# An attention-and-MLP kernel whose program up to the end of unit 0 is written out as one list of operations per engine

## The chip, the cores and the metric

One core of a Trainium2 chip runs the program. The metric is the device time of one execution in microseconds (us). Of the kernel before there are three timed runs, and one profiled execution of its own.

## The reference

Three stages follow one another on 4 x 768 = 3072 tokens. The first is a recurrence per head (8 heads, 48 channels) with a complex decay, of which only the real part is read; the two others are two-layer networks, with softplus and with ELU.

```
mag = sqrt(a_re^2 + a_im^2);  scale = min(mag, 0.999) / (mag + 1e-6);  a = (a_re + i a_im) * scale
S[t] = a[t] * S[t-1] + outer(k[t], v[t])          (S complex, 48 x 48 per head)
y[t] = q[t] . Re S[t]
x = y as [3072, 384]
x = softplus(x @ w_in) @ w_out                     (384 -> 2048 -> 384)
out = elu(x @ w2_in) @ w2_out                      (384 -> 2048 -> 384)
```

## The kernel before

The recurrence is computed by chunks of 128 steps. The decays are turned into running sums of log magnitude and of phase (in turns), q and k are multiplied by exp(+sum), exp(-sum) and by the cosine and sine of the phase, and then a chunk is a masked product of q and k with v, plus q times a state carried from chunk to chunk.

Work units: 24 chunks `c` of 128 tokens; three chunks are a unit `u` of 384 tokens (`NU` = 8 units). The preparation ("prep") of q and k runs in passes: unit 0 is prepared in three passes 0, 1, 2 of 128 tokens (tiles 128x384), each later unit `u` in one pass `u + 2` of 384 tokens (tiles 128x1152). Pass `n` has 23 VectorE operations (`DVE_OPS`: r t s sq sgn h1 h2 mc, the scans pscan and lscan, wrap1 wrap2 pcarry, clamp lcarry least bad, the products qd kd qc qs kc ks) and 13 ScalarE operations (`ACT_OPS`). Two sets of tables are loaded into ScalarE in turn (`table`, L590): one with exp and log, one with arctan and sine.

After the prep the four products are turned into `qT` and `kT` (96 partitions, head by head) by DMAs inside the chip: `turn_q` on SyncE's queue (L360) for qc and qs, `turn_k` on GpSimd's (L563) for kc and ks, three DMAs for each part and pass. `qT` and `kT` exist once, so a unit may be turned only when the last chunk of the unit before it has been read.

On TensorE a chunk is six items: S0, S1 (masked by VectorE into `prob`, L871), T0, T1 (transposes of k, copied by ScalarE into `k2`, L662), Y (the output, copied to `xh` by ScalarE, L671, and its low half `xl` made by VectorE, L877) and G (the new state, added by VectorE). They share two PSUM banks in a fixed order (`BANKED`), so an item waits until the item two before it has been emptied.

A network step `g` (16 for a unit, `FT` = 16) is `hidden(g)` (H, nine products of 384 columns into `hps`) and `project(g)` (P, nine products into `acc`). In between ScalarE makes softplus in three operations (L680, L682, L684), VectorE adds (L898), rounds (`gh`, L907) and subtracts (`gl`, L912). Every number is split into a high and a low half, and so are the weights: 16 pieces, each loaded by SyncE into one of six slots of `stage`, rounded by ScalarE (L706) and subtracted by VectorE (L919). H of unit 0 needs the pieces one after another, and H(0) needs all three chunks of unit 0.

All engines work in order. What stands where is decided in three ways. Up to the first network step the order is that of the loops in each engine's block: VectorE and ScalarE go through groups of operations, each group for the three passes, with weight pieces between the groups; SyncE and GpSimd issue their turning DMAs part by part, each for the three passes. From step 0 on, the prep operations and the chunk items of later units are put at steps by the tables `PREP_START`, `CHUNK_START`, `PREP_DVE`, `PREP_ACT` and `ITEMS` (a start and a scale in steps for each unit), and `queue_times` sorts what SyncE and GpSimd issue. Operations of unit 1's prep whose place is before step 0 are `FIRST_DVE` and `FIRST_ACT`, which go between the chunks of unit 0. `warm_up(48)` on TensorE multiplies weights into `hps[0]` 48 times once the first products of pass 0 are there (L1086); nothing reads these products. GpSimd also reduces a flag per pass (`check`) and, if it were set, would compute a chunk in another way (`general`; with this data the flag is not set and the branch is skipped).

After unit 7's step 15 the second network runs over six tiles of 512 tokens.

Of the kernel before, what the change touches and what calls it, by code (L numbers as in the profile page):

```python
# [56 lines left out]
ACT_OPS = ["abs_re", "ln_re", "inv_re", "sq_re", "sq_im", "atan", "ln_w", "inv_mag", "ln_eps", "exp_up", "exp_down", "abs_turn", "trig"]  # L57
# [56 lines left out]
def prep_times(offsets, after=-1.0):  # L114
# [35 lines left out]
def queue_times():  # L150

    times = []
    for u in range(1, NU):
        start, scale = PREP_START.get(u, (FT * (u - 2), 1.0))
        times += [(start + scale * PREP_DVE[part] + 0.5, ("turn", u, part)) for part in PARTS]
        if u > 1:
            times.append((start + scale * PREP_DVE["bad"] + 0.3, ("check", u)))
# [1003 lines left out]
```

## Time and profile before

| | us |
|---|---|
| median of three runs (1074.56 to 1075.66) | 1074.73 |
| the profiled execution, its own time | 1075.25 |
| its span, first to last instruction | 1073.1 |
| PE busy (TensorE products) | 962.4 (90%) |
| DVE busy (VectorE) | 641.8 (60%) |
| ACT busy (ScalarE) | 558.2 (52%) |
| first product of chunk 0 | at 66.7 |
| first hidden product | at 104.7 |
| first product of chunk 3 (unit 1) | at 155.1 |
| end of P(15), the last of unit 0 | at 206.1 |

Busy time counts an engine's instructions; products are pipelined, so a busy PE isn't PE at its peak. "Granted clock" is the share of full speed that TensorE was given: 1.00 is 2.4 GHz, 0.50 is 1.2 GHz. Times "at" are from the start of the span.

### The profile page before, as it was taken

To read this page: it belongs to the slowest core of one execution; us is meant where nothing else is said; L and a number is where in the kernel's file an instruction comes from. 1 tells how busy PE (TensorE), PEld (TensorE's weight loads), DVE (VectorE), ACT (ScalarE), POOL (GpSimd) and SP (SyncE) were. 2 spreads that over 40 slices of the span, in tenths; PEclk is the share of its full clock that TensorE was granted. 3 is DMA by queue.
4 is the path that set the end of the run, shared out by engine and by line. 5 is a ranking of instruction groups with operands and counts; after the bars stand their busy time and mean duration, and the time that the engine had idled before them with its cause. 6 is when DMAs were issued, how large, how long until landed. Compare 5 with 4: busy or idle time off the path is not lost.

```text
span 1073.1 us, 16251 instructions
## 1 busy us (share of the span) xinstructions
PE 962.4 (90%) x6352; PEld 873.3 (81%) x6352; DVE 641.8 (60%) x1084; ACT 558.2 (52%) x893; POOL 36.8 (3%) x76
## 2 busy tenths in 40 slices
PE   0068669969999999999999999999999999999998
PEld 0067658869889999999999999888888888888886
DVE  6825767768687787877874467534545344444433
ACT  8425654675776856768664377433333333333332
POOL 0120010000100101001010000000000000000000
PEclk9976889989999999999999999999999999999999
DMA  7471082171550915509053044100101010010000
GB/s 252 146 134 39 39 133 63 32 150 48 71 147 22 167 41 77 149 11 164 10 73 59 1 140 148 52 1 20 40 1 59 1 58 2 1 59 1 30 0 30
DMA packets 35681, 71.67 MB, mean 67 GB/s; under 512 B 4208, under 2 KB 20720, under 8 KB 35568
## 3 DMA queue, kind: packets, MB, share of 16 engines
q1 hardware_dynamic: 32304, 60.90, 22.0%
q0 software_dynamic: 3264, 9.44, 6.6%
q8 instruction: 50, 0.82, 0.3%
q14 instruction: 63, 0.52, 0.2%
HBM read 42.01 MB, written 9.44 MB: 48 GB/s over the span
## 4 chain that ended last, share of the span: by engine, by line
PE 73%; DVE 9%; DMA 8%; ACT 5%; issue 3%; POOL 1%; SPq 0%; ACTq 0%; DVEq 0%; POOLq 0%
PE acc L1074 10%; PE hps L1054 10%; PE acc L1076 10%; PE acc L1075 10%; PE hps L1056 10%; PE hps L1055 10%; DMA kT<-kq 7%; PE aps L1005 5%; PE aps L1034 4%; PE aps L1027 2%; PE aps L1009 1%; POOL kT L563 1%; ACT L590 1%; DVE t_b L809 1%; DMA stage<-w_in_dram 1%
## 5 line engine op out<-in xcount | busy, mean ns | idle before, releaser
L691 ACT ACTIVATE sp<-hps 128x512 f32<-128x512 f32 x96 | 57.5, 599 | 224.1 <-PE hps L1056 224.1
L898 DVE SCALAR_TENSOR_TENSOR sp<-hps,sp 128x384 f32<-128x384 f32 (+1 forms) x224 | 136.2, 608 | 49.7 <-ACT sp L684 40.6
L909 DVE TENSOR_SCALAR gh<-sp 128x512 fp32r<-128x512 f32 x96 | 41.0, 427 | 202.9 <-PE acc L1076 202.9
L1074 PE MATMUL acc<-gh,wb_h 128*128 128x384 f32 x384 | 134.8, 351 | 3.0 <-DVE gl L912 2.3
L1076 PE MATMUL acc<-gh,wb_l 128*128 128x384 f32 x384 | 129.2, 337 | 0.0
L1075 PE MATMUL acc<-gl,wb_h 128*128 128x384 f32 x384 | 129.1, 336 | 0.0
L1074 PE MATMUL acc<-gh,wa_h 128*128 128x512 f32 x288 | 112.0, 389 | 0.0
L1075 PE MATMUL acc<-gl,wa_h 128*128 128x512 f32 x288 | 112.0, 389 | 0.0
L1076 PE MATMUL acc<-gh,wa_l 128*128 128x512 f32 x288 | 112.0, 389 | 0.0
L680 ACT ACTIVATE sp<-hps 128x384 f32<-128x384 f32 x128 | 62.5, 488 | 58.8 <-PE hps L1056 58.4
L907 DVE CAST gh<-sp 128x384 fp32r<-128x384 f32 x128 | 45.5, 356 | 79.1 <-PE acc L1076 78.4
L1005 PE MATMUL aps<-qT,kT 96*128 96x128 f32 x384 | 59.5, 307 | 36.2 <-DMA kT<-kq 27.0
L1005 PEld LDWEIGHTS aps<-qT,kT 96*128 96x128 f32 x384 | 56.4, 219 | 39.5 <-issue 29.1
L1054 PE MATMUL hps<-xh_even,wa_h 128*128 128x384 f32 x192 | 69.2, 360 | 11.0 <-DVE sp L898 9.0
L1074 PEld LDWEIGHTS acc<-gh,wb_h 128*128 128x128 f32 x384 | 72.7, 189 | 6.4 <-issue 4.7
L912 DVE TENSOR_TENSOR gl<-sp,gh 128x384 fp32r<-128x384 f32 x128 | 71.5, 558 | 4.4
L1075 PEld LDWEIGHTS acc<-gl,wb_h 128*128 128x128 f32 x384 | 72.7, 189 | 0.1
L1076 PEld LDWEIGHTS acc<-gh,wb_l 128*128 128x128 f32 x384 | 72.4, 188 | 0.0
L682 ACT ACTIVATE sp<-sp 128x384 f32<-128x384 f32 x128 | 67.3, 526 | 4.1
L684 ACT ACTIVATE sp<-sp 128x384 f32<-128x384 f32 x128 | 67.2, 525 | 4.0
L1054 PE MATMUL hps<-xh_odd,wa_h 128*128 128x384 f32 x192 | 67.4, 351 | 1.6 <-DVE xl_odd L877 1.6
L914 DVE SCALAR_TENSOR_TENSOR gl<-sp,gh 128x512 fp32r<-128x512 f32 x96 | 66.5, 692 | 3.3
(133 smaller groups left out, 2043.0 us busy)
## 6 DMA issues: line engine op xcount, KB each, us to landing
stage<-w_in_dram SPq DMA_DIRECT2D x16, 384.0 KB, 3.8
stage<-w_out_dram SPq DMA_DIRECT2D x16, 384.0 KB, 3.4
vs<-v_in_dram SPq DMA_DIRECT2D x24, 224.0 KB, 2.6
qq<-qT_in_dram SPq DMA_DIRECT2D x8, 576.0 KB, 4.0
kq<-kT_in_dram SPq DMA_DIRECT2D x8, 576.0 KB, 5.1
y<-y_sb SPq DMA_DIRECT2D x24, 192.0 KB, 6.7
x_in<-y SPq DMA_DIRECT2D x6, 768.0 KB, 5.2
out_dram<-y_sb SPq DMA_DIRECT2D x18, 256.0 KB, 2.3
```

The lines of the kernel that those rows point to most:

```text
L682: A(e, e, ACT.Exp, scale=-1.0).then_inc(sp_step, 1)
L684: A(e, e, ACT.Ln, bias=1.0).then_inc(sp_step, 1)
L898: V.scalar_tensor_tensor(whole, hps[g % 3][:, 0:width(u)], 0.0, whole, ALU.max, ALU.add).then_inc(g_sum, 1)
L912: V.tensor_tensor(lo, whole, hi.bitcast(F32), ALU.subtract).then_inc(g_lo, 1)
L914: V.scalar_tensor_tensor(lo, whole, -1.0, hi.bitcast(F32), ALU.add, ALU.subtract).then_inc(g_lo, 1)
L1005: last = MM(ps[:, h * P:(h + 1) * P], kT[0:D2, i * HG + h, at_time(c)], qT[0:D2, i * HG + h, at_time(c)], start=True, stop=True)
L1054: MM(ps, w_h[:, f, kk, :], x_h[:, kk, :], start=kk == 0, stop=False)
L1055: MM(ps, w_h[:, f, kk, :], x_l[:, kk, :], start=False, stop=False)
L1056: last = MM(ps, w_l[:, f, kk, :], x_h[:, kk, :], start=False, stop=kk == KT - 1)
L1074: MM(ps, w_h[:, f, d, :], gh[:, g % 2, 0:n], start=f == 0, stop=False)
L1075: MM(ps, w_h[:, f, d, :], gl[:, g % 2, 0:n], start=False, stop=False)
L1076: last = MM(ps, w_l[:, f, d, :], gh[:, g % 2, 0:n], start=False, stop=f == FT - 1)
```

## The change

Five lists of names take the place of the loops before step 16, one for each engine (`FIRST_PE`, `FIRST_DVE`, `FIRST_ACT`, `FIRST_SP`, `FIRST_POOL`); each engine goes through its own list and then enters its step loop at step 16. A name is an operation and its pass, chunk or step; `W` is the next weight piece, `TRIG` and `EXP` are table loads, `sp1` to `sp3` the three parts of softplus. The lists cover chunks 0 to 5, H(0) to H(18), P(0) to P(15), the prep of units 0 and 1 and most of that of unit 2, and all weight pieces. Since the order within a pass may now differ, waits count places in the order of that pass (`DVE_ORDER`, `ACT_ORDER`).

Apart from the order: `warm_up(48)` is gone. The ScalarE operation `trig` becomes two, `cos` and `sin`. `exp_down` writes over its input `y` instead of `z`, `kd` reads `y`, and so `abs_turn`, which overwrites `y`, now waits for `kd`. `split_g` becomes `split_hi` and `split_lo`. Some waits are added (`h2` on `h1`, `load_a` on the squares of ScalarE, `xl` of unit 1 on the weight pieces). The tables for the units from 2 on have other starts and scales.

```diff
-PREP_START = {1: (-9.0, 1.0), 2: (6.0, 0.85), 3: (19.5, 0.9), 4: (33.5, 0.95)}
-CHUNK_START = {1: (7.0, 2.1), 2: (21.0, 2.8), 3: (36.0, 3.1), 4: (51.0, 3.4)}
+PREP_START = {2: (4.0, 0.45), 3: (19.0, 0.7), 4: (32.0, 0.75), 5: (47.0, 0.95)}
+CHUNK_START = {2: (20.0, 2.4), 3: (32.5, 3.5), 4: (48.5, 3.5), 5: (65.5, 3.6)}
...
+FIRST_DVE = """
+sq.0 r.0 t.0 mc.0 s.0 r.1 t.1 lscan.0 s.1 sgn.0 clamp.0 h1.0 lcarry.0 least.0 bad.0 h2.0 sq.1 pscan.0 sq.2 mc.1 sgn.1 wrap1.0 qd.0
+wrap2.0 r.2 pcarry.0 t.2 kd.0 h1.1 s.2 mc.2 lscan.1 h2.1 kc.0 sgn.2 qc.0 ks.0 pscan.1 clamp.1 qs.0 h1.2 wrap1.1 lcarry.1 least.1
+bad.1 wrap2.1 h2.2 qd.1 pcarry.1 kd.1 lscan.2 pscan.2 clamp.2 kc.1 lcarry.2 least.2 bad.2 qc.1 W wrap1.2 S0.0 S1.0 flag.0 qs.1
+ks.1 wrap2.2 qd.2 pcarry.2 kd.2 W kc.2 Y0.0 G0.0 ks.2 qc.2 W qs.2 W S0.1 S1.1 flag.1 W r.3 sq.3 t.3 mc.3 Y0.1 s.3 G0.1 W S0.2
+flag.2 sgn.3 S1.2 h1.3 h2.3 lscan.3 Y0.2 pscan.3 clamp.3 wrap1.3 add.0 lcarry.3 least.3 bad.3 hi.0 W add.1 wrap2.3 lo.0 pcarry.3
+hi.1 add.2 kd.3 lo.1 W hi.2 add.3 lo.2 qd.3 add.4 hi.3 W lo.3 kc.3 hi.4 ks.3 lo.4 qc.3 add.5 qs.3 hi.5 add.6 W hi.6 lo.5 W G0.2
+add.7 W lo.6 W hi.7 r.4 lo.7 sq.4 add.8 S0.3 flag.3 W S1.3 hi.8 t.4 add.9 W mc.4 lo.8 W s.4 Y0.3 add.10 hi.9 add.11 lo.9 hi.10
+lo.10 G0.3 S0.4 lscan.4 sgn.4 S1.4 hi.11 h1.4 lo.11 h2.4 add.12 Y0.4 hi.12 pscan.4 G0.4 lo.12 clamp.4 S0.5 S1.5 wrap1.4 lcarry.4
+least.4 bad.4 wrap2.4 add.13 Y0.5 add.14 hi.13 pcarry.4 hi.14 lo.13 kd.4 lo.14 add.15 add.16 hi.15 lo.15 hi.16 lo.16 kc.4 ks.4
+add.17
+""".split()
+
+FIRST_ACT = """
+abs_re.0 sq_re.0 ln_re.0 sq_im.0 inv_re.0 abs_re.1 ln_w.0 ln_re.1 inv_re.1 inv_mag.0 ln_eps.0 TRIG atan.0 sq_re.2 sq_re.1 sq_im.2
+atan.1 sq_im.1 abs_re.2 EXP ln_w.1 ln_re.2 exp_up.0 ln_w.2 inv_re.2 exp_down.0 inv_mag.1 ln_eps.1 abs_turn.0 TRIG cos.0 atan.2 W
+sin.0 W W EXP inv_mag.2 exp_up.1 exp_down.1 W ln_eps.2 abs_turn.1 TRIG cos.1 EXP exp_up.2 exp_down.2 TRIG sin.1 T0.0 T1.0 W
+abs_turn.2 cos.2 Y0.0 sin.2 abs_re.3 EXP ln_re.3 inv_re.3 sq_im.3 T0.1 sq_re.3 T1.1 ln_w.3 Y0.1 W TRIG atan.3 EXP inv_mag.3 T0.2
+ln_eps.3 W T1.2 Y0.2 W W sp1.0 sp2.0 sp3.0 sp1.1 sp2.1 exp_up.3 sp3.1 sp1.2 sp2.2 exp_down.3 sp3.2 sp1.3 sp2.3 W sp3.3 abs_turn.3
+sp1.4 sp2.4 sp3.4 TRIG cos.3 sp1.5 sin.3 EXP sp2.5 sp3.5 abs_re.4 sp1.6 sp2.6 sp3.6 sp1.7 ln_re.4 W sp2.7 W sp3.7 W inv_re.4
+sq_re.4 sp1.8 sq_im.4 sp2.8 sp3.8 W sp1.9 sp2.9 ln_w.4 sp3.9 W T0.3 sp1.10 T1.3 sp2.10 W sp3.10 sp1.11 sp2.11 Y0.3 sp3.11
+inv_mag.4 sp1.12 ln_eps.4 sp2.12 TRIG atan.4 EXP sp3.12 sp1.13 T0.4 Y0.4 sp2.13 sp3.13 sp1.14 T1.4 sp2.14 sp3.14 exp_up.4
+exp_down.4 Y0.5 sp1.15 sp2.15 sp3.15 sp1.16 sp2.16 sp3.16 abs_turn.4 TRIG cos.4 sin.4 sp1.17 EXP sp2.17 sp3.17
+""".split()
+
+FIRST_PE = """
+S0.0 S1.0 T0.0 T1.0 Y0.0 G0.0 S0.1 S1.1 T0.1 T1.1 Y0.1 G0.1 S0.2 S1.2 T0.2 T1.2 Y0.2 H.0 H.1 H.2 H.3 H.4 P.0 H.5 G0.2 P.1 P.2 H.6
+P.3 H.7 P.4 H.8 H.9 P.5 H.10 P.6 S0.3 P.7 S1.3 H.11 T0.3 T1.3 Y0.3 G0.3 H.12 P.8 S0.4 H.13 S1.4 P.9 T0.4 P.10 T1.4 Y0.4 H.14 P.11
+G0.4 S0.5 S1.5 P.12 Y0.5 H.15 H.16 P.13 P.14 P.15 H.17 H.18
+""".split()
+
+FIRST_SP = """
+W qk.0 W const v.0 v.1 v.2 W W a.1 W qc.0 qs.0 qc.1 W qs.1 general.0 v.3 qc.2 W qs.2 general.1 qk.1 W v.4 W a.2 general.2 W W W W
+W v.5 qc.3 W qs.3 qk.2 W general.3 v.6 general.4 v.7 general.5 v.8
+""".split()
+
+FIRST_POOL = """
+check.0 ks.0 kc.0 check.1 kc.1 check.2 general.0 ks.1 kc.2 ks.2 general.1 general.2 check.3 kc.3 ks.3 general.3 general.4
+general.5
+""".split()
...
+def after_first(times, first):
+    return [(max(at, float(FT)), what) for at, what in times if len(what) == 3 or f"{what[0]}.{what[1] + CH - 1}" not in first]
+DVE_AT = slots_per_step(after_first(DVE_PREP, FIRST_DVE) + DVE_CHUNK, 3)
+ACT_AT = slots_per_step(after_first(ACT_PREP, FIRST_ACT) + ACT_CHUNK, 2)
...
             def load_a(u):
...
+                for n in passes_of(u - 1):
+                    dma.wait_ge(act_prep[n], max(act_n("sq_re", n), act_n("sq_im", n)))
+                    dma.wait_ge(prep[n], dve_n("sgn", n))
...
                 elif what == "exp_down":
+                    acted("exp_up")
                     done("bad")
-                    last = A(z, y, ACT.Exp, scale=-1.0)
+                    last = A(y, y, ACT.Exp, scale=-1.0)
                 elif what == "abs_turn":
-                    acted("exp_down")
+                    done("kd")
+                    done("pcarry")
                     last = A(y, x, ACT.Abs)
+                elif what == "cos":
                     acted("abs_turn")
+                    last = A(y, y, ACT.Sin, scale=-TWO_PI, bias=half_pi[:, 0:1])
...
+                elif what in DVE_OPS or what == "flag":
+                    prepare(what, int(at[0]))
+                elif what in ("add", "hi", "lo"):
+                    {"add": add, "hi": split_hi, "lo": split_lo}[what](int(at[0]), int(at[0]) // FT)
+                else:
+                    evacuate(what[0], int(at[0]), int(what[1]))
+            for step in range(FT, STEPS1 + STEPS2):
...
-            def warm_up(n):
-
-                pe.wait_ge(w_hi, 1)
-                pe.wait_ge(prep[0], dve_n("ks"))
-                for i in range(n):
-                    MM(hps[0][:, 0:TU], wa_h[:, i % 2, 0, :], wa_h[:, 0, :, :].rearrange("p k n -> p (k n)"), start=True, stop=True)
-
-            warm_up(48)
             pe.wait_ge(const_loaded, 48)
+            for name in FIRST_PE:
+                what, at = name.split(".")
+                if what == "H":
+                    hidden(int(at), lambda at: None)
+                elif what == "P":
+                    project(int(at), lambda at: None)
+                else:
+                    attention(what[0], int(at), int(what[1]))
+            for step in range(FT, STEPS1 + STEPS2):
```

## Rows read from the trace of the kernel before

**Rows 1.** Waits of PE: engine, line, releaser; us in total, times, longest

```profile
PE hps L1086 <- DVE kq L861: 52.3, 1, 52.3
PE aps L1005 <- DMA kT<-kq: 27.0, 6, 8.8
PE hps L1054 <- DVE sp L898: 9.0, 2, 8.6
```

**Rows 2.** Busy time by stretch: engines (instructions), granted clock, DMA share, GB/s

```profile
66.70:104.60 37.90, 29.92 (x279) 26.64 (x280) 17.55 (x21) 16.80 (x21) 1.05 (x2) 0.61 0.20 60
104.60:155.05 50.45, 30.86 (x157) 28.79 (x155) 37.47 (x56) 34.57 (x50) 3.66 (x7) 0.86 0.48 76
155.05:206.10 51.05, 47.82 (x450) 45.39 (x451) 33.23 (x56) 26.63 (x40) 0.38 (x1) 0.94 0.19 61
206.10:1073.10 867.00, 843.86 (x5423) 762.80 (x5421) 512.20 (x856) 446.06 (x728) 20.99 (x41) 0.99 0.26 57
```

**Rows 3.** The same view, at the places where the clock changes

```profile
104.60:109.70 5.10, 5.06 (x31) 4.74 (x29) 4.78 (x6) 2.31 (x3) 0.00 (x0) 1.00 0.74 248
118.20:123.30 5.10, 5.03 (x16) 5.03 (x17) 4.10 (x10) 5.00 (x8) 0.00 (x0) 0.50 0.00 0
...
155.00:161.00 6.00, 5.90 (x24) 5.93 (x25) 1.34 (x3) 1.94 (x2) 0.00 (x0) 0.50 0.58 197
231.50:236.20 4.70, 4.70 (x17) 4.70 (x18) 2.42 (x3) 0.83 (x1) 0.00 (x0) 0.50 0.74 249
```

**Rows 4.** Timeline of PE: start, us, what [idle before, releaser]

```profile
52.32 9.93 PE L1086 MATMUL hps<-wa_h 128*128 128x384 f32 x48 [52.32 <-DVE kq L861]
66.72 3.75 PE L1005 MATMUL aps<-qT,kT 96*128 96x128 f32 x16 [4.47 <-DMA kT<-kq]
...
104.71 0.42 PE L1054 MATMUL hps<-xh_even,wa_h 128*128 128x384 f32 x1
...
155.10 2.05 PE L1005 MATMUL aps<-qT,kT 96*128 96x128 f32 x8 [8.32 <-DMA kT<-kq]
...
206.12 0.33 PE L1054 MATMUL hps<-xh_odd,wa_h 128*128 128x384 f32 x1
```

**Rows 5.** Timeline of ScalarE at the start

```profile
4.59 0.52 ACT L605 ACTIVATE t_d<-re 128x384 f32<-128x384 f32 x1 [2.57 <-DMA im<-aT_im_dram]
...
14.49 1.28 ACT L590 ACT_TABLE_LOAD   x1
15.79 1.35 ACT L626 ACTIVATE t_b<-t_d 128x384 f32<-128x384 f32 x3
```

**Rows 6.** Timeline of VectorE: a last product of chunk 0 and of unit 1

```profile
50.56 0.56 DVE L854 TENSOR_TENSOR qq<-qq,t_b 128x384 f32<-128x384 f32 x1
...
139.55 1.35 DVE L861 TENSOR_TENSOR kq<-kq,t_b 128x1152 f32<-128x1152 f32 x1
```

**Rows 7.** VectorE by shape: busy us, mean ns of one, idle before

```profile
L912 DVE TENSOR_TENSOR gl<-sp,gh 128x384 fp32r<-128x384 f32 x128 | 71.5, 558 | 4.4
...
L919 DVE TENSOR_TENSOR wa_l<-stage,wa_h 128x768 fp32r<-128x768 f32 x16 | 15.2, 948 | 0.6 <-ACT wa_h L706 0.6
L816 DVE TENSOR_TENSOR_SCAN t_d<-t_d,l_carry,t_a 128x384 f32<-128x384 f32 x12 | 11.3, 997 | 0.0
...
L844 DVE TENSOR_TENSOR qq<-qq,t_a 128x1152 f32<-128x1152 f32 x7 | 9.5, 1351 | 0.0
```

**Rows 8.** Timeline of SyncE: an issue

```profile
7.20 0.46 SPq L432 DMA_DIRECT2D sides<-sides_dram  x1
```

**Rows 9.** DMA issues up to 240: KB each, median us to landing

```profile
qT<-qq SPq DMA_DIRECT2D x6, 192.0 KB, 7.7
kT<-kq POOLq DMA_DIRECT2D x6, 192.0 KB, 12.3
...
qT<-qq SPq DMA_DIRECT2D x9, 64.0 KB, 5.4
...
sides<-sides_dram SPq DMA_DIRECT2D x1, 192.0 KB, 7.3
```

More of the change, by code:

```diff
@@ L56 @@
            "least", "bad", "qd", "kd", "qc", "qs", "kc", "ks"]
-ACT_OPS = ["abs_re", "ln_re", "inv_re", "sq_re", "sq_im", "atan", "ln_w", "inv_mag", "ln_eps", "exp_up", "exp_down", "abs_turn", "trig"]
+ACT_OPS = ["abs_re", "ln_re", "inv_re", "sq_re", "sq_im", "atan", "ln_w", "inv_mag", "ln_eps", "exp_up", "exp_down", "abs_turn", "cos", "sin"]
 def pass_of(c):
@@ L111, in slots_per_step, with prep_times @@
     return table
[L114 removed]
+def prep_times(offsets):
     times = []
@@ new lines, with order_by_pass @@
+""".split()
[7 more added lines that the diff above has]
+ACT_AT = slots_per_step(after_first(ACT_PREP, FIRST_ACT) + ACT_CHUNK, 2)
+def order_by_pass(first, table, ops):
+    names = [name.split(".") for name in first if name.split(".")[0] in ops]
+    order = {n: [what for what, at in names if int(at) == n] for n in range(len(PASSES))}
+    for key in sorted(table):
+        for what, *at in table[key]:
+            if len(at) == 1 and what in ops:
+                order[at[0] + CH - 1].append(what)
+    assert all(sorted(done) == sorted(ops) for done in order.values())
+    return order
@@ L168, in queue_times @@
     times.append((X2_AT - 5.0, ("load_x2", 0)))
-    return [what for at, what in sorted(times, key=lambda x: x[0]) if at >= 0]
+    done = [f"{what}.{n}" for what, n in ((name.split(".") + [0])[:2] for name in FIRST_SP + FIRST_POOL)]
+    names = {"turn": lambda u, part: f"{part}.{u + CH - 1}", "load_a": lambda u: f"a.{u}", "load_qk": lambda u: f"qk.{u}",
+             "check": lambda u: f"check.{u + CH - 1}"}
+    return [what for _, what in sorted(times, key=lambda x: x[0]) if what[0] not in names or names[what[0]](*what[1:]) not in done]
 def v_column(h, part):
@@ L622, in prepare @@
                 elif what == "atan":
-                    if load:
-                        table(TRIG)
                     done("s")
@@ L746, in _ @@
                         if len(at) == 1:
+                            if what in ("atan", "cos"):
+                                table(TRIG)
                             prepare(what, at[0] + CH - 1)
+                            if what in ("atan", "sin"):
+                                table(EXP_LOG)
                         else:
@@ L750, in _ @@
                     if slot == 0 and step + 2 < STEPS1:
-                        softplus(step + 2, (step + 2) // FT)
+                        for part in range(1, 4):
+                            softplus(step + 2, (step + 2) // FT, part)
                     elif slot == 0 and step + 2 < STEPS1 + STEPS2:
@@ L762, in _ @@
                     split_x2(u + 1 - NU)
-                rest = next(pieces, None) if u == 0 else None
-                if rest is not None:
-                    split(rest, weight_parts, w_loaded, w_hi)
             move_acc(NU + NZ - 1)
@@ L974, in _ @@
                     split_x2(u + 1 - NU)
-                rest = next(pieces, None) if u == 0 else None
-                if rest is not None:
-                    split(rest, weight_parts, w_hi, w_lo)
         @block.tensor
```

236 lines of the change are left out of this document (103 added, 133 removed).

## The prediction

> **What bounds the kernel now.** I read the stages first. From 206.1 to the end TensorE is busy 843.9 of 867.0 us at a granted clock of 0.99, so no order of the other engines can win much there. Up to 206.1 it is another kernel: nothing runs on PE until 52.3, from 66.7 to 104.6 the clock is 0.61, from 104.6 to 155.05 PE is busy for 30.9 of 50.5 us, and only from 155.05 on is it busy for 47.8 of 51.05 [rows 2]. PE's waits say who is late: 52.3 us for the first products of the prep, 27.0 us in six waits for the turned k (4.5, 8.3 and 8.8 at the first chunks of units 0, 1 and 2, the rest at later units) and 9.0 us in two for the added softplus [rows 1]. The last of these stands behind unit 1's scans on VectorE. So the start is bound by the order of the queues, not by the amount of work: the prep is done part by part for all three passes, and chunk 0's last products come at 50.6 to 52.1 [rows 6] though most of the work ahead of them belongs to chunks 1 and 2.
>
> The change touches this start and the tables of units 2 to 5. I follow four marks: S0 of chunk 0 (66.7 now), H(0) (104.7), S0 of chunk 3 (155.1) and the end of P(15) with H(18) (206.1) [rows 4]. Work after the last mark is the same in both kernels.
>
> **Prices.** In a full queue VectorE starts an operation 0.08 us before the last one ends. So the mean durations [rows 7] give spacings of 0.47 for a 128x384 operation with two inputs, 0.87 for a weight piece, 1.27 for a 128x1152 product and 2.7 for the three scans of a later unit. For unit 0 I use 0.47, 0.34 (one input), 1.25 (three scans in a row with the sync between them) and 0.15 (the small ones), and 0.32 for `gh`. These last four are my estimates from the spacing of neighbours of the rows shown.
>
> **Mark 1, S0 of chunk 0.** ScalarE's list has 11 operations before the first TRIG. They start at 4.6 [rows 5] and take about 0.5 each: 10.1; the load 1.3, `atan.0`: 11.9. VectorE comes to `h2.0` at about 14, where it needs the constants, issued to 7.66 and landing 7.3 after the issue: 14.5 [rows 8, 9]. From `h2.0` to `qs.0` the list holds 15 two-input operations, 6 one-input ones, 3 scan groups and a small one: 7.05 + 2.04 + 3.75 + 0.15 = 13.0, so `qs.0` is ready at 27.5. Beside it ScalarE must deliver `exp_down.0` (two table loads and some 14 operations after 10: about 18.5), `cos.0` after `kd.0` and a third load (22.9) and `sin.0` behind `atan.2` and a weight piece (24.6); none is later than VectorE's own place for its reader. SyncE issues `a.1`, a weight piece, `qc.0` and `qs.0` from about 24.5 on and ends near 29.9; with 5.4 to landing [rows 9] S0 can start at 35.3. It gains 31.4.
>
> The split by passes costs ScalarE four more table loads (eight for unit 0 where there were four), three of the eight on the way to `sin.0`. The row shows 1.28 us of load and the next operation 1.30 after its start [rows 5], and this price is in the sum.
> The Trainium skill (ScalarE: Activation LUTs, section "What ACT_TABLE_LOAD costs") puts a switch at about 2.66 us, drain included. By that price `sin.0` would come some 4 us later and mark 1 at about 37; the trace disagrees, and I go by the trace.
>
> **The clock.** The 48 unread products of the old list did not help: they end at 62.3 [rows 4], and chunk 0 to 2 still ran at 0.61 [rows 2]. Taking them away costs nothing that the rows show. Their removal is worth nothing either, since PE was waiting.
> The Trainium skill (TensorE: Matmul & The Clock Gate, "Part 1: The HAM clock gate") has the clock throttled by default and released by activity, which speaks against removing products ahead of real work; by it chunk 0 starts at 1.2 GHz. It did so in the trace anyway, behind a wait of 4.5 us, so the sum is the same by both.
>
> **Mark 2, H(0).** Chunk 0 takes 8.9 us to the end of G at the lower clock (66.7 to 75.6 in the trace). VectorE does S0, S1, the flag, `qs.1` and `ks.1` in this order, so the turning of chunk 1 can't start before 35.3 + 3.8 + 0.7 + 0.6 = 40.4; with 2.0 of issue and 5.4 of landing S0 of chunk 1 starts at 47.8. This wait of 3.6 is new. Y of chunk 1 ends 9.1 later and is out of the bank 1.2 after that: chunk 2 starts at 58.6 (its turning, issued at 47 to 50, has landed by 55), its Y ends at 67.5, and with the copy by ScalarE and the subtraction by VectorE H(0) starts at 69.5 instead of 104.7. Here the old order had unit 1's prep ahead of each `xl` on VectorE and lost 3.8 us twice; in the new list the nearest prep operations end before Y does, if only by a few tenths. It gains 35.2 in all.
>
> **Mark 3, S0 of chunk 3.** Now VectorE is the bound. After `Y0.2` come a scan, `clamp` and `wrap1`, so `add.0` ends near 74. From `add.0` to `qs.3` the list holds 6 adds, 5 `hi`, 5 `lo`, 3 weight pieces, 7 products of 128x1152 and four small ones: 2.8 + 1.6 + 2.4 + 2.6 + 8.9 + 0.4 = 18.7, so unit 1's products are complete at 92.7. From the last product to S0 the old kernel took 155.1 - 140.9 = 14.2 [rows 4, 6]; a single part on SyncE's queue lands 1.9 + 7.7 after its first issue, one on GpSimd's 12.3 [rows 9]. The ends are 102.3 and 106.9; the k products stand ahead of `qs.3` in the new list, so I take 104. PE has H(0) to H(10) and P(0) to P(6) by then, 18 x 1.56 = 28.1 us of work (nine products each; 27 wide ones fill 4.7 of the 5.1 us behind 104.6 [rows 3], 0.174 each), paced by the `add` and `lo` in VectorE's list to about 100: it waits about 4 where it waited 8.3. It gains 51.
>
> **Mark 4, the end of P(15).** From chunk 3 to P(15) the old kernel took 51.05 us for three chunks, nine H and nine P, 3 us of it through the 6 us at clock 0.50 and 3.2 in waits [rows 2, 3]. The new list has one H fewer: 49.5. VectorE has 39.0 us of work in the same stretch (nine steps of `add`, `hi`, `lo`, the products and scans of unit 2, three weight pieces, three chunks), so PE stays the bound. The end is 104 + 49.5 = 153.5, a gain of 52.6 on 206.1. Bounds: 147 with no wait and the full clock (51.05 - 3.0 - 3.2 = 44.8 for the old set, 43.3 for the new one, from 104); 165 if each chunk loses 4 us once more.
>
> **Unit 2.** The old kernel waited 8.8 for unit 2's k and ran the next 4.7 us at 0.50 [rows 1, 3]. Now `kc.4` and `ks.4` stand behind `hi.16`, which needs P(14), so they end at 152.2, and `qd.4`, `qc.4`, `qs.4` come in step 16, at 157.8. Turned that is 169 to 172. PE comes to S0 of chunk 6 four steps after mark 4, at 166 to 167. I take a wait of 3, and 1 us that `lo.17` and `add.18` lose behind the three products: 4.8 less waiting, and I count 1 for the clock.
>
> **Units 3 to 5.** Unit 3's prep is squeezed into 9.3 steps that also hold unit 2's chunks. VectorE then has 9.3 x 1.27 of softplus, 25.1 of prep and 7.4 of chunks, 44.3 us, against 29.0 + 16.8 = 45.8 on PE (16.8 is what three chunks leave of the 44.8 above, less eighteen times 1.56). That is nearly full, and an engine that works in order and waits for ScalarE will not hold it. The distance from the last product to the first chunk falls from 4.8 to 4.4 steps (1.3 us more wait), that of unit 5 grows. I take 3 us of loss; the bounds are 0 and 12. `exp_down` in place costs nothing: it frees no engine time, and its new wait of `abs_turn` on `kd` holds ScalarE only where VectorE is late, which is in the same 3 us. The later units have the same tables as before.
>
> **The sum.** Span 1073.1 and 2.15 around it make 1075.25, 0.5 above the median of the runs shown. 1075.25 - 52.6 - 5.8 + 3 = 1019.9, say 1020.
>
> **The rivals.**
> A: more of it is won. If the clock rises during chunk 1 or 2, and PE meets chunk 3 turned, mark 4 is at 147 and unit 2 does not wait: 1020 - 7 - 3 - 2 = 1008. For it: 104.6 to 109.7 shows the full clock at once when wide products follow one another [rows 3]. Against: chunks 0 to 2 never reached it.
> B: VectorE can't keep up in units 2 and 3, and the wait moves to the chunks of unit 3: up to 9 us more, 1029. For it: 44.3 of 45.8 us. Against: in 155.05 to 206.10 VectorE was busy 33.2 of 51 us [rows 2], and PE still waited only 3.2.
> C: the queues at the start. GpSimd has `general.0` ahead of `ks.1`, SyncE has `general.0`, `v.3` and two weight loads ahead of `qs.2`. One that waits holds all behind it. If each of the chunks 1, 2 and 3 comes 5 us late, the end is 15 us later: 1035. The trace has no row of GpSimd's branch between DMAs, so this can't be excluded.
> D, the slower side: the clock. At 118.2 to 123.3, 155 to 161 and 231.5 to 236.2 the clock was 0.50 after a wait of 8 us [rows 3]. The new order feeds PE step by step from 69.5 on, through VectorE. If the clock stayed at 0.50 from H(0) to mark 4, 71 us of work at full clock (28.1 + 43.3) would take 68 us more than in my sum, and the time would be 1088. It decides from 55 us on, that is if four fifths of the stretch run slow. Against: every stretch of the trace in which H and P follow each other is back at 1.00 within 6 us.
> That rule of the Trainium skill's TensorE page, a clock that idle time takes back, is the one that would carry D; the trace agrees only with its short form.
> E: the lists do not change the order that matters (the prep of chunk 0 comes no sooner): the waits of 52.3 stay and the time is within 0.2% of before. The lists were read above; this needs an unseen wait in front of pass 0.
>
> **How the numbers follow.** My forecast has 0.50, A 0.15, B 0.19, C 0.12, D 0.03, E 0.01. About 0.2% (2.1 us) is what a measurement of this kernel can tell from no change. Faster by more than that: 0.96; within: 0.01; slower: 0.03. The range reaches to A and C: 1005 to 1038.
>
> **What would show it.** Right: PE's first S at 33 to 38, with no L1086; H(0) at 67 to 73; chunk 3 at 101 to 108 after a wait below 5; `y_sb` of unit 0 moved from about 154 on; a wait for kT of about 3 at unit 2. Wrong: the first S after 45 (a queue of the start), a clock of 0.50 between 110 and 150 (D), waits of PE for VectorE above 5 us in all between 165 and 215 (B), or a changed length from unit 5 on, which nothing here explains.

## The result and the profile after

The changed kernel takes 1027.3 us (median of four runs, 1026.26 to 1028.85), the kernel before beside it 1075.2 (four runs, 1074.56 to 1075.98). The ratio is 0.9555, 95% interval 0.9539 to 0.9572: 48 us or 4.5% faster. Forecast were 1020 and a range of 1005 to 1038. The profiled execution took 1028.85 us with a span of 1027.1, so it stands 1.5 above the median.

The page of the changed kernel, busy time and TensorE in 40 slices (it answers to the table of before):

```profile
PE 954.8 (93%) x6304; PEld 866.9 (84%) x6304; DVE 636.3 (62%) x1084; ACT 561.8 (55%) x897; POOL 37.3 (4%) x76
...
PE   0589797998999999999999999999999999999998
...
PEclk9859899898999999999999999999999999999999
```

What has gone is TensorE's idle time: PE is only 7.6 us less busy than before, less than the 9.9 of the 48 unread products [rows 4]. The waits of PE in the changed kernel (engine, line, releaser; us in total, times, longest) answer to [rows 1]:

```profile
PE aps L1061 <- DMA qT<-qq: 35.7, 1, 35.7
PE aps L1061 <- issue: 11.9, 2, 6.3
PE aps L1061 <- DMA kT<-kq: 8.2, 5, 4.8
PE aps L1090 <- ACT k L728: 4.8, 3, 2.6
PE acc L1130 <- DVE gl L988: 2.5, 3, 1.9
PE hps L1110 <- DVE sp L970: 2.3, 2, 2.1
```

The first line is the start, 66.7 us before. The two "issue" waits are S0 of chunk 3 and of chunk 6: there the last of several semaphores came from a transfer into `qT` that the view doesn't name. Together with the k transfers that is 20.1 us behind the start, all but 1.8 (chunk 1) at the first chunk of a unit.

The same engine's timeline (start, us, what, [idle before, releaser]) gives the four marks and the places behind them, against [rows 4]:

```profile
35.66 3.75 PE L1061 MATMUL aps<-qT,kT 96*128 96x128 f32 x16 [35.66 <-DMA qT<-qq]
...
46.12 3.75 PE L1061 MATMUL aps<-qT,kT 96*128 96x128 f32 x16 [1.77 <-DMA kT<-kq]
...
114.10 2.05 PE L1061 MATMUL aps<-qT,kT 96*128 96x128 f32 x8 [6.31 <-issue]
...
166.16 0.44 PE L1130 MATMUL acc<-gh,wb_h 128*128 128x384 f32 x1 [1.90 <-DVE gl L988]
...
179.83 2.05 PE L1061 MATMUL aps<-qT,kT 96*128 96x128 f32 x8 [5.57 <-issue]
...
244.86 2.04 PE L1061 MATMUL aps<-qT,kT 96*128 96x128 f32 x8 [4.79 <-DMA kT<-kq]
```

H(0) starts at 70.73, and P(15) and H(18) end at 158.87. In stretches between the marks (busy time and instructions of PE, PEld, DVE, ACT, POOL; granted clock, DMA share, GB/s), against [rows 2, 3]:

```profile
35.60:70.70 35.10, 28.87 (x264) 25.52 (x264) 27.51 (x41) 23.54 (x31) 4.72 (x9) 0.65 0.64 189
70.70:114.10 43.40, 34.80 (x179) 33.67 (x179) 33.16 (x51) 32.27 (x48) 3.57 (x7) 0.85 0.58 97
114.10:160.60 46.50, 46.22 (x450) 44.33 (x450) 38.69 (x64) 30.69 (x48) 3.64 (x6) 0.96 0.25 83
160.60:1027.10 866.50, 844.92 (x5412) 763.41 (x5412) 510.18 (x856) 444.81 (x724) 19.02 (x37) 0.99 0.26 57
179.80:185.50 5.70, 5.67 (x22) 5.70 (x23) 2.42 (x3) 3.23 (x3) 0.00 (x0) 0.50 0.81 247
244.80:250.00 5.20, 5.14 (x19) 5.17 (x20) 0.80 (x2) 3.81 (x4) 0.00 (x0) 0.50 0.78 212
```

| mark | before | forecast | after | off |
|---|---|---|---|---|
| 1: S0 of chunk 0 | 66.7 | 35.3 | 35.7 | +0.4 |
| 2: H(0) | 104.7 | 69.5 | 70.7 | +0.9 on its stretch |
| 3: S0 of chunk 3 | 155.1 | 104 | 114.1 | +8.9 on its stretch |
| 4: end of P(15) | 206.1 | 153.5 | 158.9 | -4.7 on its stretch |
| from mark 4 to the end | 867.0 | 864.2 | 868.2 | +4.0 |

The last column, with -0.4 for the time around the span, makes the 9.0 us between 1019.9 and 1028.85, but for the rounding.

### The profile page after: what moved, and what is told of

It reads as the page before. It is cut to its first block, busy times and chain, and to the rows that moved or that the text cites. A ratio compares the mean times of both kernels' runs of the same rounds, so it can differ in the third digit from the quotient of the medians.

```text
span 1027.1 us, 16241 instructions
## 1 busy us (share of the span) xinstructions
PE 954.8 (93%) x6304; PEld 866.9 (84%) x6304; DVE 636.3 (62%) x1084; ACT 561.8 (55%) x897; POOL 37.3 (4%) x76
## 4 chain that ended last, share of the span: by engine, by line
PE 75%; DMA 8%; DVE 5%; ACT 4%; issue 4%; SPq 1%; POOL 1%; ACTq 0%; DVEq 0%; POOLq 0%
PE acc L1130 11%; PE hps L1110 11%; PE acc L1132 11%; PE acc L1131 11%; PE hps L1112 11%; PE hps L1111 11%; DMA kT<-kq 5%; PE aps L1061 4%; PE aps L1090 3%; PE aps L1083 2%; DMA qT<-t_a 2%; ACT L656 1%; POOL kT L628 1%; PE aps L1065 1%; DMA sides<-sides_dram 1%
## 5 line engine op out<-in xcount | busy, mean ns | idle before, releaser
L1061 PE MATMUL aps<-qT,kT 96*128 96x128 f32 x384 | 60.0, 310 | 55.7 <-DMA qT<-qq 35.7
```

The costliest lines, as they stand in the source:

```text
L1061: last = MM(ps[:, h * P:(h + 1) * P], kT[0:D2, i * HG + h, at_time(c)], qT[0:D2, i * HG + h, at_time(c)], start=True, stop=True)
```

## Why the third mark came late: the price of turning

The chain of work that ended last, through this place in the changed kernel (start us, us, what):

```profile
93.30 1.28 DVE t_a L918
94.66 0.57 SPq L426
95.27 0.84 SPq L426
96.15 11.80 DMA qT<-t_a
107.95 6.15 issue
114.10 2.05 PE aps L1061 x8
```

VectorE's product `qc.3` (`t_a`) ends at 94.6, SyncE issues, and the DMA lands 12 us later where a single part had landed within 7.7 [rows 9]. The view of DMA issues, cut to 88 to 116 us of the changed kernel, shows all four parts (KB each, median us from issue to landing):

```profile
kT<-t_c POOLq DMA_DIRECT2D x3, 192.0 KB, 4.8
kT<-kq POOLq DMA_DIRECT2D x3, 192.0 KB, 7.9
qT<-t_a SPq DMA_DIRECT2D x3, 192.0 KB, 11.4
qT<-qq SPq DMA_DIRECT2D x3, 192.0 KB, 13.6
```

The later a part is issued, the longer it takes: they share the DMA engines. Between 92 and 114 us these are busy to 0.92 (the same view as the stretches):

```profile
92.00:114.00 22.00, 13.68 (x69) 13.04 (x67) 14.81 (x21) 15.10 (x23) 3.06 (x6) 0.85 0.92 125
```

So the turning of a unit, twelve transfers of 192 KB, is one block of DMA work. From its first issue to its last landing it took 22.2 us here (91.9 to 114.1) and 21.6 before unit 2 (158.2 to 179.8); in the old kernel's trace it had taken 21.4 before unit 1 (133.7 to 155.1) and 21.8 before unit 2. The forecast's upper price was 14.2 from the last product, which in the old order came 7.2 us after the first issue. In the new order it comes 4.4 after it (at 96.3, first issue at 91.9), so less of the block is over by then, and 17.8 are left.

## The experiments

The kernel before was timed beside each variant; a ratio is to that. The changed kernel has 0.9555 [0.9539, 0.9572].

One thing has to be known for the comparisons of marks below. Up to the first of unit 1's four products that are turned (some 88 us), the lists of the changed kernel, e3, e4, e6, e7, e8 and e10 are the same, yet their traces don't agree there. The first hidden products ran at half the clock (0.50) in the changed kernel and in e3, and at the full one in e6, e7 and e10. The stretch from H(0) on in e7 (its row in the changed kernel stands at mark 3 below):

```profile
70.70:76.00 5.30, 4.93 (x28) 4.93 (x29) 5.27 (x11) 3.88 (x8) 0.01 (x1) 1.00 0.35 137
```

H(0) starts at 70.7 and 71.1, but unit 1's last product ends at 96.3 in the changed kernel and 96.6 in e3, and at 93.8, 93.9 and 93.8 in e6, e7 and e10. So about 2.4 us of any shift of chunk 3 can be this clock and not the edit. S0 of chunk 0 differs too: 35.4 to 38.2 in these traces.

**Order of the parts** (e6): VectorE makes the q products first.

```diff
-qd.3 add.4 hi.3 W lo.3 kc.3 hi.4 ks.3 lo.4 qc.3 add.5 qs.3
+qd.3 add.4 hi.3 W lo.3 qc.3 hi.4 qs.3 lo.4 kc.3 add.5 ks.3
```

> The changed kernel with unit 1's products on VectorE in the order qc, qs, kc, ks, the order of the kernel before, in place of kc, ks, qc, qs. Theory 1 (the last part issued lands 12 to 14 us later whichever queue it is on, since all twelve transfers share the engines): chunk 3's S0 stays at 113 to 116 and then waits for k. Theory 2 (SyncE's transfers of q are the slow ones, being behind a weight load): S0 comes 3 us or more earlier.

1028.59 us, ratio 0.9593 [0.9565, 0.9621]. The view of DMA issues of this kernel from 85 to 113 us has the q cosine parts at 4.9, the q sine parts at 8.2, then k at 11.6 and 14.6; the first issue is at 88.9 and the last landing at 111.1, again 22.2 us. TensorE now waits for the other queue:

```profile
111.06 2.05 PE L1061 MATMUL aps<-qT,kT 96*128 96x128 f32 x8 [6.58 <-DMA kT<-kq]
```

S0 is 3.0 us earlier than in the changed kernel, which by the expectation would speak for theory 2. But the last product ends 2.5 us earlier here, for the clock, and from it to S0 it is 17.3 us, before 17.8. It is not SyncE's queue and not q: whatever is issued last lands last, at the end of the same block.

**The weight piece between the q parts** (e7): SyncE loads it behind `qs.3`.

```diff
-W v.5 qc.3 W qs.3 qk.2 W general.3
+W v.5 qc.3 qs.3 W qk.2 W general.3
```

> The changed kernel with SyncE's weight load between qc.3 and qs.3 moved behind qs.3. The load took 1.35 us to issue and moves 384 KB beside the turning. Theory (bandwidth and issue of that load delay qs.3): S0 of chunk 3 comes 1.5 to 3 us earlier and the time is 1 to 3 us less. Rival (only the number of small packets of the turning counts): S0 moves by under 0.7 us.

1025.63 us, ratio 0.9557 [0.9529, 0.9586]. The block is 21 us long instead of 22.2 (89.5 to 110.4), and S0 waits 6.02 us. S0 comes at 110.6, 3.5 us earlier; 2.4 of it are the earlier last product, as said above, and 1.1 can be the edit. The time can't be told from that of the changed kernel: the weight load is not what makes the block long.

**Other work in front of S0** (e8): P(7) and H(11) go ahead of it; e10 does e7 and e8 together.

```diff
-... P.5 H.10 P.6 S0.3 P.7 S1.3 H.11 T0.3
+... P.5 H.10 P.6 P.7 H.11 S0.3 S1.3 T0.3
```

> The changed kernel with P(7) and H(11) ahead of S0 of chunk 3 on TensorE, where PE waited 6.3 us for the turned q. Theory (the wait is dead time that other ready work can fill): the wait falls by 3.1 to about 3 us, mark 4 and the time by 2 to 4 us. Rival (VectorE and ScalarE, whose lists are unchanged, follow S0.3 and set the pace, or P(7) and H(11) aren't ready): the wait shows up again within the next chunk, time within 1 us.

> The changed kernel with both small edits at once: P(7) and H(11) ahead of chunk 3's S0, and the weight load behind qs.3. If each takes away a different part of the wait (the load 1 to 2 us of it, the two items fill 3.1 of the rest), the time is 3 to 5 us under 1027. If what VectorE and ScalarE do behind S0.3 sets mark 4, it is within 2 us of each edit alone, 1025.6.

e8: 1025.73, ratio 0.9564 [0.9537, 0.9592]; e10: 1026.16, ratio 0.9547 [0.9523, 0.9571]. PE's timeline of e8:

```profile
111.77 0.44 PE L1111 MATMUL hps<-xh_even,wa_h 128*128 128x384 f32 x1 [2.91 <-DVE sp L971]
```

The wait for q is gone, and PE waits 2.9 us for VectorE's softplus in its place. The first product of step 16 comes at 157.5 instead of 160.9, yet the total is the same within the intervals; e10 waits 3.2 us at the same place and has it at 157.5 as well. e7, without the two items in front, has it at 157.3, so these 3.4 us are not shown to be the edit's. The two edits don't add.

**Smaller transfers** (e9 and e11). In e9 units 1 to 7 are turned chunk by chunk, 36 transfers of 64 KB, and S0 waits for its own chunk only; a queue issues nothing before both of its parts are there. e11 cuts them alike, but leaves them part by part, each issued when it is there. In outline:

```diff
+for s0 in range(t0, t0 + t, P):
+    for p in parts:       # e9: both parts; e11: the one part of this call
         for kk in range(KT):
             ...
-            dma.dma_start(qT[p0:p0 + D // KT, :, t0:t0 + t], src[:, kk, t0:t0 + t]).then_inc(turned[part][n], 16)
+            dma.dma_start(qT[p0:p0 + D // KT, :, s0:s0 + P], srcs[p][:, kk, s0:s0 + P]).then_inc(turned[p][s0 // P], 16)
```

> The changed kernel with the turning of units 1 to 7 cut by chunks: 12 transfers of 64 KB for the first chunk of a unit, then 12 for the second, 12 for the third, issued once the last product of each queue is there, and S0 waits for its own chunk's alone. Theory (twelve transfers of 192 KB take 22 us from the first issue to the last landing in both kernels, at units 1 and 2, and S0 waits for all): chunk 3's S0 comes at 104 to 109 with a wait below 2 us, the waits at units 2 and 3 go as well, and with the slow stretches behind them the time is 8 to 20 us less than 1027. Rival (transfers of 64 KB, with a third of the bytes in a row, are so much slower, or 18 issues on each queue so much longer, that the first chunk lands no sooner): S0 at 112 or later, and the chunks behind it wait too, time equal or worse.

> The changed kernel with each part's turning cut into three transfers groups by chunk, but part by part as before (first the cosine products for all three chunks, then the sine products), where e9 went chunk by chunk. S0 waits for its own chunk's share. Theory (e9 lost because ScalarE's squares of the next unit, which wait for all of kc and qc, stand ahead of softplus in its queue and these parts landed last): with kc and qc landing first again, the waits of 13.7 and 9.0 us in later units go, S0 of chunk 3 comes 2 to 6 us earlier than 114, and the time is 1018 to 1027. Rival (the 18 issues on each queue and the smaller transfers are what cost in e9): the time stays over 1040.

e9: 1055.45, ratio 0.981 [0.9788, 0.9832]; e11: 1029.62, ratio 0.9598 [0.9559, 0.9637]. Both expectations of a gain fell. The block is as long as before (e9: 94.4 to 117.2, 22.8 us), only its ends are dealt out otherwise. e9's S0 of chunk 3 doesn't wait. It comes at 108.6. But the squares of unit 2 on ScalarE write where the cosine parts of unit 1 are read, and these now end with the whole block. ScalarE's timeline of e9:

```profile
104.42 1.17 ACT L693 ACTIVATE t_b<-t_b 128x1152 f32<-128x1152 f32 x1
114.75 1.16 ACT L700 ACTIVATE t_a<-re 128x1152 f32<-128x1152 f32 x1 [9.17 <-DMA qT<-t_a]
115.82 0.47 ACT L763 ACTIVATE sp<-hps 128x384 f32<-128x384 f32 x1
```

The softplus behind them is 9 us late, and PE waits for it, and at later units for VectorE's mask or ScalarE's copy as well. PE's timeline of e9:

```profile
119.33 0.69 PE L1126 MATMUL hps<-xh_even,wa_h 128*128 128x384 f32 x1 [7.23 <-DVE sp L986]
...
320.08 0.66 PE L1126 MATMUL hps<-xh_odd,wa_h 128*128 128x384 f32 x1 [13.71 <-issue]
...
488.87 0.90 PE L1081 MATMUL aps<-ident,kT 96*128 96x96 f32 x4 [9.04 <-DVE prob L957]
```

e11 keeps the cosine parts in front. It meets unit 1, 2 and 3 with waits of 3.98, 2.63 and 1.16 us (6.31, 5.57 and 4.79 in the changed kernel) and reaches unit 3 12 us earlier, and gives it all back at 301.6, where PE waits 12.27 us. At that place GpSimd's timeline of e11 shows what the many issues cost:

```profile
282.30 3.87 POOL L631 DMA_DIRECT2D kT<-t_d  x7 [20.16 <-DVE t_d L930]
...
292.60 1.57 POOL L631 DMA_DIRECT2D kT<-kq  x3 [3.03 <-issue]
...
300.01 1.05 POOL L631 DMA_DIRECT2D kT<-kq  x2 [1.60 <-issue]
```

Eighteen issues take 18.8 us with gaps of up to 3 us between them; in the changed kernel the six before unit 1 take 3.3. What holds GpSimd in these gaps the profile doesn't show. How they reach PE the kernel's code shows: the first hidden product of a unit also waits for `x_final`, which GpSimd raises in `general` for the unit's last chunk, and in its queue that stands behind the 18 issues. The last of them ends at 301.06 and PE starts at 301.60; in e9 the same pair is 319.2 and 320.08, the wait of 13.71 above. So these two waits are the price of the many issues. The rest of e9's loss against the changed kernel (27 us by the ratios) came with when the cosine parts are issued and land: e11, with as many transfers, is 5 us behind it by the ratios, and the intervals overlap. e9 changed the order and the time of issue together, and the two weren't tested apart.
The Trainium skill (DMA: Bandwidth & Descriptors, "Why small descriptors are slow (HBM only)") has transfers inside the chip free of the penalty that small pieces have elsewhere. The trace agrees as to the block: with pieces a third as long it took 22.8 us against 22.2.

**Unit 0 in the old order** (e5), with the rest of the new lists kept:

```diff
-sq.0 r.0 t.0 mc.0 s.0 r.1 t.1 lscan.0 s.1 sgn.0 clamp.0 h1.0 lcarry.0 ...
+r.0 t.0 s.0 r.1 t.1 s.1 r.2 t.2 s.2 W sq.0 sq.1 sq.2 W sgn.0 h1.0 ...
...
-check.0 ks.0 kc.0 check.1 kc.1 check.2 general.0 ks.1 kc.2 ks.2
+check.0 check.1 check.2 kc.0 kc.1 kc.2 ks.0 ks.1 ks.2 general.0
```

> The changed kernel with the prep of unit 0 in the old order again on all four queues: part by part for the three passes, with as many weight pieces between the parts (9 on VectorE, 10 on ScalarE), the turning part by part, the loads as before. From S0 of chunk 0 on all lists are the changed ones, without the pieces done already. Theory (pass by pass is what starts chunk 0 early): S0 comes at about 66 again. As 8 weight pieces less (7 us of VectorE) remain behind it, mark 4 moves by less than the 31 us, by some 18 to 25, and the time is 1045 to 1052. Rival (the gain sits in the order behind chunk 0, where the old lists put unit 1's prep ahead of the chunk's own work): the time is under 1040.

1059.25 us, ratio 0.9874 [0.9845, 0.9904]. S0 of chunk 0 comes at 72.9, that is 6.2 us later than in the kernel before. The variant put a weight piece ahead of the first `qc` on VectorE, and ScalarE rounds it only behind the sines and a table load. VectorE's timeline of e5:

```profile
54.22 0.96 DVE L996 TENSOR_TENSOR wb_l<-stage,wb_h 128x768 fp32r<-128x768 f32 x1 [5.36 <-ACT wb_h L776]
```

Chunk 3 comes at 143.6 after a wait of 8.1, and mark 4 some 31 us later than in the changed kernel; the time is 34 us longer by the ratios. I had expected 1045 to 1052, that weight pieces loaded early would win part of it back. They didn't. Going through unit 0 pass by pass is worth up to 34 of the 48 us, and about 28 if the 6.2 us that this variant loses beyond the old order are taken off (an estimate: not all of a delay at mark 1 need reach the end). The rest comes from the places behind it.

**The tables of units 2 to 5** (e3 has those of before; e4 puts the chunks of units 2 and 3 later):

```diff
-PREP_START = {2: (4.0, 0.45), 3: (19.0, 0.7), 4: (32.0, 0.75), 5: (47.0, 0.95)}
-CHUNK_START = {2: (20.0, 2.4), 3: (32.5, 3.5), 4: (48.5, 3.5), 5: (65.5, 3.6)}
+PREP_START = {2: (6.0, 0.85), 3: (19.5, 0.9), 4: (33.5, 0.95)}                    # e3
+CHUNK_START = {2: (21.0, 2.8), 3: (36.0, 3.1), 4: (51.0, 3.4)}                    # e3
+CHUNK_START = {2: (21.8, 2.2), 3: (34.3, 3.3), 4: (48.5, 3.5), 5: (65.5, 3.6)}    # e4
```

> The changed kernel with the starts and scales of units 2 to 5 of the kernel before. Theory (the tables brought nothing, since they squeeze unit 3's prep and ask for its first chunk after 4.4 steps): the time is 0 to 6 us better than 1027.3, with shorter waits for the turned k at units 2 and 3. Rival (the new tables are part of the gain, since they let unit 2 and 3 start sooner): 3 to 10 us worse.

> The changed kernel with the chunks of units 2 and 3 put 1.8 steps later and a little closer (2: 21.8, 2.2; 3: 34.3, 3.3), nothing else. Theory (PE waits 5.6 and 4.8 us there with other work at hand, and each wait costs half of the 5 to 6 us behind it, which run at 0.50 of the clock): both waits and both slow stretches go, 12 to 15 us less than 1027.3. Rival (the work is only put off, since the chunks must end before the next unit's H): the waits come back at H of units 2 and 3 and the time is within 3 us.

e3: 1034.3, ratio 0.9615 [0.9596, 0.9635]; e4: 1037.56, ratio 0.9649 [0.9631, 0.9666]. The old tables are 6.5 us slower by the ratios: with them PE still waits at the first chunks (3.78 us at 253.76, 2.61 at 391.22), and for `xl` as well, 5.5 us in four waits against 1.4 in one. My theory that the chunks should simply come later fell with e4, 10 us slower by the ratios. PE's timeline of e4:

```profile
188.94 0.90 PE L1065 MATMUL aps<-ident,kT 96*128 96x96 f32 x4 [4.83 <-DVE prob L941]
...
253.28 0.55 PE L1065 MATMUL aps<-ident,kT 96*128 96x96 f32 x4 [2.06 <-DVE prob L941]
...
319.86 2.05 PE L1061 MATMUL aps<-qT,kT 96*128 96x128 f32 x8 [5.31 <-issue]
```

The waits for the turned k of units 2 and 3 are gone. In their place PE waits for VectorE's mask, since the chunk items now meet the next unit's prep, and unit 4, whose turning may only begin when unit 3's last chunk is read, is late in its turn.

**The unread products** (e1: the kernel before without them; e12 and e2: the changed kernel with 48 and 96, behind the last product of pass 0):

```diff
-            warm_up(48)      # e1
+            warm_up(48)      # e12
+            warm_up(96)      # e2
```

> The kernel before without its 48 unread products, and nothing else. Theory (the gain is the order of the start): PE waited there anyway and chunks 0 to 2 ran at 0.61 of the clock with them, so the time stays within 2 us of 1075. Rival (the unread products raise the clock for real work, or hold a bank or a queue): over 3 us slower or faster, with another granted clock between 66 and 104 us.

> The changed kernel with the 48 unread products back, once ks of pass 0 is there. In e2 96 of them began at 24.9 and ended at 43.7, the first item of chunk 0 then ran at full clock; 48 should end at about 35 to 36, when the turned q and k land. Theory (chunks 0 to 2 are paced by the exchange of PE, ScalarE and VectorE, so their clock is worth little): H(0) comes within 2 us of 70.7 and the time is within 2 us of the changed kernel. Rival (a clock raised ahead of chunk 0 lasts): chunk 0 to 2 at full clock, H(0) at 62 to 66 and the time 3 to 8 us less.

> The changed kernel with 96 unread products ahead of chunk 0, once ks of pass 0 is there. They end some 8 to 20 us after the turned q and k have landed, while the other engines go on. Theory (what follows chunk 0 is a chain through PE and VectorE in turn): the end moves by nearly the whole delay of chunk 0's first product, 8 to 18 us. Rival (VectorE, the weights and the turning of unit 1 set the pace after the start, so chunk 0 has slack): the delay is absorbed by mark 3 and the end moves by less than a third of it.

e1: 1078.35 (ten runs), ratio 1.0034 [1.0019, 1.005]. e12: 1025.8, ratio 0.9553 [0.9516, 0.9591]. e2: 1032.21, ratio 0.9605 [0.9586, 0.9624].

PE's timeline of e12:

```profile
25.34 10.87 PE L1142 MATMUL hps<-wa_h 128*128 128x384 f32 x48 [25.34 <-ACT wa_h L775]
...
36.57 2.02 PE L1061 MATMUL aps<-qT,kT 96*128 96x128 f32 x16 [0.35 <-issue]
...
46.03 3.76 PE L1061 MATMUL aps<-qT,kT 96*128 96x128 f32 x16 [3.61 <-DMA kT<-kq]
```

In the new order 48 products just fit in front of S0, and its sixteen products take 2.02 us instead of 3.75. Behind the next wait, of 3.6 us, chunk 1 is at 3.76 again. H(0) comes 2.0 us earlier. Chunk 3 comes 2.2 earlier, which is within what the clock alone moved it above, and in the total nothing can be told. With 96, S0 is 8.1 us late and the total about 5.
The Trainium skill (TensorE: Matmul & The Clock Gate, "Part 1: The HAM clock gate") has the clock halved by default and released by activity. The trace agrees: what differs ahead of S0 is the activity alone, and its length halves.

e1 says otherwise of the old kernel: without the products it is 0.3% slower. Its one trace meets chunk 3 at 153.4 instead of 155.1 and is still 1.8 us ahead at 391. The 2.6 us that it loses behind unit 0 are nearly all at the first chunk of unit 5: it waits 1.95 us for the turned k there instead of 1.13, and then runs 3.4 us at half the clock, where the kernel before kept 1.00. PE's timeline and the stretch in e1:

```profile
435.12 1.82 PE L1005 MATMUL aps<-qT,kT 96*128 96x128 f32 x8 [1.95 <-DMA kT<-kq]
...
435.40:438.80 3.40, 3.40 (x15) 3.40 (x14) 1.35 (x4) 3.31 (x6) 0.00 (x0) 0.50 0.77 248
```

But the traced execution took 1076.06 us, among the fastest of the ten, and no trace shows the others, nor what the unread products have to do with this wait. So the cause of the 3.6 us stays open.

## Why the prediction was right, and where not

The forecast of the total was 7 us too low (1020 for 1027.3), inside its range. Part of that nearness is luck: the stretches to mark 3 took 10.1 us more than forecast, the next one 4.7 less, and the rest 4.0 more.

**What bounds it: right.** The start was bound by the order of the queues. e5 shows it: the pass-by-pass order alone is worth some 28 to 34 us of 48.

**Mark 1 and the table loads: right,** 35.7 for 35.3. The price of 1.28 us for a load stood in this sum, and the mark came within 0.4 us of it. That it is so near is in part luck: the same start took 35.4 to 38.2 in the traces of the variants. The four added loads were not tested by themselves.

**Mark 2: right,** 70.7 for 69.5. The new wait before chunk 1 was 1.8 instead of 3.6, and the k copy on ScalarE cost 2.6 us that I hadn't named.

**Mark 3: wrong by 10 us; the step that failed is the price of turning.** "I take 104" stood between ends of 102.3 and 106.9, taken from single parts of an old trace where the other parts were partly over. The blocks read above take 21 to 22.8 us from the first issue, with either queue last and in either size. Of the 10.1 us 6.5 are this price: 17.8 from the last product instead of the 11.3 between 92.7 and 104. The other 3.6 are VectorE's: `qs.3` ended at 96.3, not 92.7. H(0) came 1.2 later than forecast, and the hidden products that `add.0` and `add.1` wait for ran at half the clock:

```profile
70.70:76.00 5.30, 5.27 (x16) 5.27 (x17) 4.38 (x6) 2.21 (x4) 0.00 (x0) 0.50 0.20 78
```

I had laid H and P there at full speed, 1.56 us each. Where the same products ran at the full clock, in e6, e7 and e10, `qs.3` ended at 93.8 or 93.9, so the clock is 2.4 of the 3.6, and the late H(0) the rest. (The sum has a slip of 0.5 us besides: `add.0` "ends near 74", and is counted again from there.)

**Mark 4: 158.9 for 153.5.** The stretch took 44.8 us where 49.5 was forecast, so nearly half of the loss at mark 3 came back. The term that was wrong is what I carried over from the old stretch: 3.2 us in waits and 3 us for the slow clock. In the new one PE is idle for 0.3 us, and 3.5 us at 0.50 (114.1 to 117.6) cost 1.7, together 4.2 less. That a later S0 lets the other engines get ahead would explain the missing waits, and e8 speaks for that: with the wait at S0 removed, 2.9 us of waiting for softplus appear.

**Unit 2: the wait was 5.57, not 3.** The last product ended 6.4 us behind mark 4 (at 165.2) instead of 4.3, and the turning took 14.6 us from there, where a wait of 3 had meant about 12; PE came 2.4 later than forecast. The clock cost half a us more than before (5.7 us at 0.50, before 4.7), not 1 less; `lo.17` lost 1.9, not 1. Instead of -5.8 this is about -1.

**Units 3 to 5: +3 was near for unit 3, but not for the total.** Unit 3 loses 2.2 us more in its wait (4.79, before 2.60). Its 5.2 us at 0.50 compare with 2.8 before, behind the old wait:

```profile
304.50:307.30 2.80, 2.80 (x11) 2.80 (x10) 1.54 (x4) 2.73 (x5) 0.00 (x0) 0.50 0.92 323
```

Together that is some 3.4. The forecast cause holds in part. VectorE wasn't nearly full: while unit 3 is prepared (183.0 to 231.4) it is busy for 38.2 of 48.5 us, where I had 44.3 of 45.8. But the chain that ended last runs through VectorE and ScalarE before this wait, and between 217 and 222 VectorE waits 1.76 and 2.38 us for ScalarE. PE is at the first chunk 8.6 us after the last product, before 12.5; the turning takes 13.4 us from that product, before 15.1. Behind mark 4 the total grew by 1.2 only. By the timelines, the waits above 0.3 us behind unit 3 are 2.6 us less in all, 2.0 of them one wait for `xl` that is gone. With unit 2's -0.9 and unit 3's 3.4 this gives -0.1, so 1.3 us stay unassigned. e3 shows that the new tables as a whole win 6.5 us in this kernel.

**The unread products: right for the new kernel,** where e12 finds no difference, and wrong for the old one. "Taking them away costs nothing that the rows show" holds for the rows of the start, but e1 is 3.6 us slower. What the edit "no unread products" brought in this change can't be more than the width of e12's interval, some 4 us either way.

**The rivals.** A needed chunk 3 turned by about 100; even e9, which waits for a third of the block only, starts it at 108.6. B's total, 1029, was near the measured one by accident: unit 3's wait grew by 2.2 us, not 9, and its waits for VectorE appear only in e4. C's waits in the queues didn't come, and e7 shows how little a load between two parts moves. D's clock was at 0.50 from 46 to 76 in the traced execution of the changed kernel, through chunks 1 and 2 and the first H, and it fell again behind the waits of 2.1 us at 99.7, 6.3, 5.6 and 4.8. But where H and P follow each other it was back within 6 us each time. E fell with mark 1. That `exp_down` in place costs nothing was not tried: with this order the version that writes `z` would wait in a circle (`exp_down.2` for `wrap2.2`, that stands behind `qs.1`, that for `sin.1` behind `exp_down.2`), so the edit is a condition of the order rather than a gain of its own. This is read from the lists.

No variant is faster than the changed kernel by more than its interval.

## What to carry to other kernels

Price a group of DMAs that keep all engines busy as one block, from its first issue to its last landing, and not from the last product by a row of a single transfer; the order of issue only chooses who gets the last place. Before cutting or reordering such a block, list everyone who waits for any part of it, the writers that reuse its source too. A wait removed at the engine that sets the end is worth only what the next late engine leaves of it: here 2.9 of 6.3 us came back at once, and the rest didn't reach the total. Before a shift of a mark is put down to an edit, look at the same place in traces whose program is the same up to there: here the clock alone moved it by 2.4 us.

## What the runs showed of the hardware

- Twelve transfers of 192 KB inside the chip took 21 to 22.2 us, at a DMA share of 0.92, and 36 of 64 KB took 22.8. That is 2.3 MB at some 105 GB/s. In the stretches right behind two such blocks 247 and 212 GB/s passed at shares of 0.81 and 0.78.
- TensorE's clock was at 0.50 for 5 to 6 us behind the waits of 4.8 and 5.6 us, and for about 3.5 behind that of 6.3. Short waits did it too, within about 1 us of the return to work: 2.8 us behind the 2.60 at unit 3 of the kernel before, 3.3 behind a wait of 2.10 for softplus at 99.7 in the changed kernel, 3.4 behind the 1.95 of e1. Behind the 1.13 at unit 5 of the kernel before and the 1.90 at 166.2 of the changed kernel it stayed at 1.00. The length of the wait does not set the length of the slow stretch.
- The clock of one stretch differed between executions of the same lists: 0.50 from 70.7 to 76 in the changed kernel, 1.00 in e7. It moved unit 1's last product by 2.4 us.
- Where sixteen S products took 3.75 us at the very start of the work of PE, the granted clock of that stretch still read 1.00, against 2.02 us for the same sixteen in e12. There the duration tells the clock, not the record. The stretch in the changed kernel:

```profile
35.60:39.40 3.80, 3.75 (x18) 3.78 (x19) 0.69 (x1) 1.02 (x2) 0.00 (x0) 1.00 0.77 158
```
